# Layer 2's accumulator is turned and summed one step earlier on VectorE

### Which function is being tuned?

```python
# x: 4 x 4096 tokens of 192; after the filter, 16384 x 192
def layer1(x): h = x @ w_in1; return (h * cos(h)) @ w_out1          # 192 -> 2048 -> 192
def layer2(x): h = x @ w_in2
               g = where(h > 0, h, exp(min(h, 0)) - 1)              # 192 -> 2048 -> 192
               return g @ w_out2
```

### Which lines change?

In VectorE's program for layer 2, the turn of acc_a and the sum of acc_b's halves move from the head of step k = 8 to the head of step k = 7, ahead of that step's g. The sum of the input of the tile after next (`sum_mid`) moves from step 7 to step 6. The turn of y_b2 (`turn_output_b`) stays in step 8, and the programs of the other engines stay as they are.

```diff
         def dve_layer2(dve):
             def step(i, c):
                 t, k = body(c)
-                if c >= 1 and k == PAIRS:
+                if c >= 1 and k == PAIRS - 1:
                     turn_output_a(dve, i, t)
                     take_last_output_b(dve, i, t)
                 if pair_exists(i, c + LEAD):
...
                 if c == 0:
                     sum_mid(dve, 0, 1)
-                if c >= 1 and k == PAIRS - 1 and tile_exists(i, t + 2):
+                if c >= 1 and k == PAIRS - 2 and tile_exists(i, t + 2):
                     sum_mid(dve, i, t + 2)
                 if pair_exists(i, c + LEAD):
                     g_hi_on_dve(dve, s2, i, c + LEAD)
```

### What did one profiled run look like?

One profiled execution on the slowest core, in us unless ns is written; L12 is line 12 of the kernel. 1 busy time (PEld: TensorE's weight loads), 2 busy tenths in 40 slices (PEclk: granted clock), 3 DMA queues, 4 the chain that ended last, 5 costly groups with the idle time before them and its releaser, 6 DMA issues.

```text
span 2419.5 us, 27901 instructions
## 1 busy us (share of the span) xinstructions
PE 2363.9 (98%) x10432; PEld 1939.1 (80%) x10432; DVE 1602.2 (66%) x1941; ACT 1573.0 (65%) x1875; POOL 1346.1 (56%) x595
## 2 busy tenths in 40 slices
PE   6999999999999999999999999999999999999998
PEld 4888888888888888887878778787787877877877
DVE  8888888888888888888764544444444444454444
ACT  6888888888888888887755444545445444454443
POOL 2555555555555555656665555555555555555554
PEclk9999999999999999999999999999999999999999
DMA  3101101001011011110111111111111111111100
GB/s 88 31 16 31 31 16 31 24 22 31 16 31 31 16 31 38 36 40 27 53 40 35 27 33 40 27 33 36 28 35 27 33 40 27 33 27 34 39 14 13
DMA packets 170039, 76.29 MB, mean 32 GB/s; under 512 B 127920, under 2 KB 148400, under 8 KB 169904
## 3 DMA queue, kind: packets, MB, share of 16 engines
q1 hardware_dynamic: 169360, 74.38, 11.6%
q10 hardware_dynamic: 544, 0.13, 0.0%
HBM read 45.12 MB, written 29.36 MB: 31 GB/s over the span
## 4 chain that ended last, share of the span: by engine, by line
PE 85%; issue 5%; ACT 4%; POOL 4%; DVE 3%; DMA 0%; ACTq 0%; DVEq 0%; POOLq 0%; PEld 0%
PE acc_a L300 26%; PE acc_b L306 17%; PE slot L253 8%; PE slot L247 8%; PE slot L248 8%; PE slot L250 8%; PE slot L252 8%; POOL g_lo L432 3%; ACT phase L929 1%; ACT phase L927 1%; DVE g_hi L420 1%; DVE out_t L388 1%; PE slot L498 1%; ACT phase L601 0%; ACT phase L610 0%
## 5 line engine op out<-in xcount | busy, mean ns | idle before, releaser
L432 POOL TENSOR_TENSOR g_lo<-g,g_hi 128x1024 fp32r<-128x1024 f32 x512 | 1248.5, 2438 | 1063.3 <-DVE g_hi L420 901.1
L949 DVE SCALAR_TENSOR_TENSOR g<-phase,slot 128x1024 f32<-128x1024 f32 x256 | 312.7, 1222 | 596.5 <-ACT phase L929 596.5
L927 ACT ACTIVATE phase<-slot 128x1024 f32<-128x1024 f32 x256 | 263.2, 1028 | 582.6 <-PE slot L253 582.6
L736 DVE TENSOR_TENSOR g<-phase,slot 128x1024 f32<-128x1024 f32 x256 | 311.7, 1218 | 172.8 <-ACT phase L618 172.8
L247 PE MATMUL slot<-xa_hi,in_a_hi 128*128 128x512 f32 x1024 | 399.9, 391 | 5.0 <-DVE g L736 4.0
L601 ACT ACTIVATE phase<-slot 128x1024 f32<-128x1024 f32 x256 | 263.6, 1030 | 212.5 <-PE slot L253 211.6
L248 PE MATMUL slot<-xa_hi,in_a_lo 128*128 128x512 f32 x1024 | 399.3, 390 | 0.0
L250 PE MATMUL slot<-xa_lo,in_a_hi 128*128 128x512 f32 x1024 | 398.7, 390 | 0.0
L252 PE MATMUL slot<-xb,in_b_hi 128*128 128x512 f32 x1024 | 398.7, 389 | 0.0
L253 PE MATMUL slot<-xb,in_b_lo 128*128 128x512 f32 x1024 | 398.6, 389 | 0.0
L300 PE MATMUL acc_a<-g_hi,out_a_hi 128*128 128x512 f32 x1024 | 322.6, 396 | 23.8 <-DVE out_t L388 23.2
(11 more groups left out here) (84 smaller groups left out, 2361.6 us busy)
## 6 DMA issues: line engine op xcount, KB each, us to landing
x_raw<-mid SPq DMA_DIRECT2D x64, 256.0 KB, 2.9
x_raw<-in_x SPq DMA_DIRECT2D x32, 256.0 KB, 2.9
mid<-y_a SPq DMA_DIRECT2D x32, 256.0 KB, 2.0
mid<-y_b SPq DMA_DIRECT2D x32, 256.0 KB, 2.2
x_t<-mid SPq DMA_DIRECT2D x64, 128.0 KB, 3.4
out<-out_t SPq DMA_DIRECT2D x128, 64.0 KB, 1.9
out<-out_t SPq DMA_DIRECT2D x128, 32.0 KB, 1.7
x_raw<-in_x SPq DMA_DIRECT2D x62, 64.0 KB, 2.7
```

What stands on the lines that cost most here:

```text
L432: pool.tensor_tensor(g_lo[:, c % G_BUFS, :], g[:, c % 2, :], g_hi[:, c % G_BUFS, :].bitcast(F32), ALU.subtract).then_inc(s.g_lo_ready, 1)
L736: dve.tensor_tensor(g[:, c % 2, :], phase[:, n, :], slots[n][:], ALU.mult).then_inc(s1.g_ready, 1)
L949: dve.scalar_tensor_tensor(g[:, (c + LEAD) % 2, :], phase[:, n, :], 1.0, slots[n][:], ALU.subtract, ALU.max).then_inc(s2.g_ready, 1)
```

### What were the times without the change?

| what | before |
|---|---|
| time, median of 3 (lowest to highest) | 2420.45 us (2420.34 to 2422.72) |
| time of the profiled execution | 2421.24 us |
| its span in the profile | 2419.5 us |
| TensorE (PE) busy | 2363.9 us, 98% |
| VectorE (DVE) busy | 1602.2 us, 66% |
| ScalarE (ACT) busy | 1573.0 us, 65% |
| GpSimd (POOL) busy | 1346.1 us, 56% |
| granted TensorE clock, mean | 0.999 |

### Faster or slower?

New time over old: 0.9864, so faster.

| what | after |
|---|---|
| time, median of 4 (lowest to highest) | 2388.21 us (2387.84 to 2388.59) |
| before, beside it (median of 4) | 2420.62 us (2420.34 to 2422.72) |
| ratio, 95% interval | 0.9864 (0.9847 to 0.9881) |
| time of the profiled execution | 2387.84 us |
| its span in the profile | 2386.1 us |

The account below looks back on a forecast made before the run. TensorE was taken to bound layer 2; 31 tile ends at 1.09 us (0.75 wait, about 0.3 slower products) make 33.8 us, and 2420.45 - 33.8 gives about 2387 us, 2384 to 2397 in 8 of 10 cases.

Parts of the forecast that it names:

- the excess of the tile-end step: Layer 2, TensorE: the step holding the wait takes 5.62 us against 4.53, so a tile's end costs 1.09 us.
- slower products behind the wait: TensorE at a tile's end: about 0.3 us beyond the 0.75 us wait, as products behind it come slower.
- 31 equal tile ends: Layer 2: 1.09 us saved at each of 31 tile ends, 33.8 us in all.
- The transpose was to leave 1.3 us: VectorE's transpose ends near 1860.65; TensorE wants the accumulator at about 1862.0, so 1.3 us to spare.
- It was to start as the last products end: VectorE's transpose at a tile's end: starts near 1859.9, where the last products end.
- the halves' sums were to end 2.07 us into it: VectorE's sums of acc_b's halves: end near 1861.6, before the products into acc_b at about 1863.4.
- g was to come 1.8 us late and be absorbed: VectorE's g starts near 1861.6, not 1859.84; its PSUM slot is wanted at about 1868.6, so the delay is absorbed.
- The forecast way to slower, g late through the slots: VectorE's late g reaches TensorE through the slots at each tile end, 22 us more, about 2442; chance of slower 0.03.

### Why was the prediction right?

The forecast was 2387 us, and 2388.21 us was measured; before it was 2420.62.

The main cause, shown: at each of 31 tile ends TensorE had to wait until VectorE had turned the one accumulator, and VectorE reached the turn only behind g, the next input's sum and a rounding. With the turn first, TensorE's wait of 23.2 us in 31 pieces is gone, and the tile-end step fell from 5.62 us to 4.53, the length of the others. With the turn and the halves' sum moved alone, and the input's sum left where it was, the kernel took 2387.79 us: the place of these two is the whole cause. The halves' sum was not moved alone, but TensorE was shown to wait for the turn only, and with the halves' sum put ahead of the turn in the old step, so that it ended 0.61 us earlier and the turn came 0.88 us later, the kernel took 2449.43 us, 28 us more than before. With the input's sum moved alone it took 2406.81 us, because that, too, lets the turn start earlier, by 0.48 us.

The size: the prediction took the excess of the tile-end step, 5.62 - 4.53 = 1.09 us, and not the wait shown for the matmul, 0.75, and so 33.8 us and not 23.2. That was the right reading. From the start of ScalarE's first instruction of layer 2 (1216.1 us before, 1216.2 after) to the last transpose (2413.1 and 2379.7) the traces lose 33.5 us, which is 1.08 per tile end. The 0.34 us above the shown wait were put down to slower products behind the wait, and that is half of them. In the trace before, the products from the first behind the stop to the next step took 2.21 us, against 2.04 undisturbed: 0.17 us. The other 0.17 us are wait that the view does not show: it counts from the recorded end of the matmul before, at 1862.18, while that first matmul, at 1862.94, comes 3.41 us into its step in place of 2.49, 0.92 us late.

The runs give the whole in one number: the time lost is counted from when the first weight load was due, which is 0.23 us before the matmul. The turn ended 0.62 us after that moment with the input's sum moved alone, 1.10 in the kernel before, and 1.99 with the turn put behind the halves' sums; the tile-end step grew by 0.58, 1.09 and 1.95. The stop holds the load and the matmul alike, in the trace before:

```profile
1862.94 0.30 PEld L300 LDWEIGHTS acc_a<-g_hi,out_a_hi 128*128 128x128 f32 x2 [1.19 <-DVE out_t L388]
1862.94 0.74 PE L300 MATMUL acc_a<-g_hi,out_a_hi 128*128 128x512 f32 x2 [0.76 <-DVE out_t L388]
```

When nothing holds it the load runs ahead, at 1844.34 for a matmul at 1844.57 in the trace after. The view of waits from 1240 to 2400 us had a row for the weight loads too, which the prediction did not use:

```profile
PEld acc_a L300 <- DVE out_t L388: 36.3, 31, 1.2
```

The measured 32.4 us lie between this wait of the loads and the 23.2 us shown for the matmuls.

The Trainium skill, "TensorE: Matmul & The Clock Gate", section "Step-by-step: what each phase is for", says that the next weights load while the current matmul runs. The trace after agrees, with the 0.23 us by which the load leads its matmul; the trace before shows that overlap lost at each stop.

Of the 33.8 us forecast the traces give back 33.5 in layer 2, and the two profiled executions differ by 33.4. The forecast counted 31 equal tile ends, but the last of them has no input left to sum, and its step took 5.12 us (2382.66 to 2387.78 in the trace before): 30 x 1.09 and 0.59 make 33.3. The medians differ by 32.4, because the profiled execution before (2421.24 us) lies 0.62 us above its median and the one after (2387.84) 0.37 below: this 1 us is the spread between executions.

The times inside the step came out as forecast. The transpose was to leave 1.3 us before TensorE wants the accumulator, and ends 1.12 us before the load and 1.35 before the matmul. It was to start as the last products end, and starts 0.42 us into the step; the halves' sums were to end 2.07 us into it and end at 2.09. g was to come 1.8 us late and be absorbed: it starts 2.12 us into the step in place of 0.31 and ends at 1845.42, while its PSUM slot is wanted two steps on, at 1846.61 + 4.53 = 1851.14, so 5.7 us are left. The forecast way to slower, g late through the slots, did not occur, not even when the input's sum stood behind g as well and the rounding began 3.45 us after the turn.

One point in the change was not needed: with g made first and the turn right behind it the kernel took 2388.52 us, since the transpose then still ends 0.11 us before the load. The place ahead of g buys 1 us of slack there and no time.

### What carries over to other kernels?

When one accumulator passes from TensorE to another engine and back, look up where in that engine's program the hand-over stands: an engine with a third of its time idle can still keep the bound engine waiting, when its program puts other work ahead of the hand-over (here VectorE turned at 1862.18 us what had been ready since 1859.9). Put the hand-over ahead of work whose result has steps of slack, and check that slack in the trace (here g had 5.7 us). Price the stop by comparing the length of the disturbed step with that of an undisturbed one, or by lateness against the weight load; the wait shown for the matmul was 0.75 of 1.09 us before, and 0.28 of 0.58 with the input's sum moved alone. The weight load's own row of waits comes nearer, a little above: 36.3 us for the 31 steps' excess of 33.3.

### What did the runs show of the hardware?

VectorE's rounding of g (128x1024, SBUF to SBUF) takes longer when it begins while GpSimd works on another pair. In the kernel with the turn and halves moved alone, the rounding that starts at 1267.88 takes 1.49 us in place of 0.69, and ends at 1269.37, 0.55 us after GpSimd's g_lo (1266.42 to 1268.82). In the changed kernel, the same step in the timeline reads:

```profile
1846.23 2.41 POOL L432 TENSOR_TENSOR g_lo<-g,g_hi 128x1024 fp32r<-128x1024 f32 x1 [3.47 <-DVE g_hi L420]
...
1846.92 1.22 DVE L949 SCALAR_TENSOR_TENSOR g<-phase,slot 128x1024 f32<-128x1024 f32 x1 [0.77 <-ACT phase L929]
...
1848.17 1.01 DVE L420 CAST g_hi<-g 128x1024 fp32r<-128x1024 f32 x1
```

The rounding ends at 1849.18, 0.54 us after GpSimd's end at 1848.64; g itself, which has one input in PSUM, keeps its 1.22 us beside the same GpSimd instruction. No semaphore joins the rounding to that g_lo. The late g makes GpSimd's g_lo late, so that it still runs when the next rounding begins. From 1240 to 2370 us this happens at 31 roundings of the changed kernel and at 31 of the one with the turn and halves moved alone, and exactly these are longer than 0.70 us; in the kernel before no rounding begins during a g_lo and none is longer. It lies off TensorE's path. No run isolated the cause.

The Trainium skill, "SBUF — State Buffer", section "Who interferes with whom", says that VectorE's copies and casts in a 2-port mode and GpSimd's instructions exclude each other for a whole instruction, and that a VectorE instruction with at most one input in SBUF, outside those modes, does not contend. Both kinds of rows here agree with that; that the rounding runs in such a mode is not shown, but it takes 0.69 us for the 1024 columns for which g takes 1.22.
